# Attention product per tile of query rows, small buffers of turned probabilities, a third weight slot in the first layer, and a new memory map

## The chip, the cores and the metric

The kernel runs on one core of a Trainium2 chip. The metric is device time in microseconds, from one launch to its end. The engines that matter are TensorE (PE in the profile, and PEld for its weight loads), VectorE (DVE), ScalarE (ACT), GpSimd (POOL), and SyncE (SP), which issues the DMAs. Each engine works through its own list in order, and waits at semaphores for the others.

## What is computed

Attention with a learned bias by distance, over 4 batches of 8 heads, 576 positions and 64 values per head, and then two layers on its output of 2304 tokens by 512:

```python
scores = q @ k.T / sqrt(64) + bias          # 576 x 576 per head
attn = exp(scores - max) ; attn /= sum(attn) + 1e-9
x = attn @ v                                 # rearranged to (2304, 512)
h = maximum(x @ w1, x @ w2, x @ w3) @ w_out  # first layer, 768 wide
y = (sigmoid(h @ w_gate) * (h @ w_val)) @ w_out2   # second layer, 1536 wide
```

Everything is float32. In the layers each factor is split into a high and a low part, and three products replace one.

## The kernel before

**Bias stage.** `position_bias` makes the bias table tile by tile in DRAM; 36 stores through four buffers. Ahead of the first tile, SyncE loads the first attention units' queries, keys and values (`AttentionInputs.sync`, 928 KB a unit, `LOADS` of them).

**Attention.** A unit `u` is a pair of heads of one batch; there are 16. A unit has five tiles of query rows, and a step is one tile: tile 0 holds the last 64 rows of both heads side by side, tiles 1 to 4 hold 128 rows each, once per head. Per step TensorE makes the scores of both heads (`scores`, L598), three steps ahead; VectorE adds the bias and takes the minimum of the negated scores (`bias_and_min`, L461); ScalarE takes the exponential (L511), two steps ahead; GpSimd scales the rows (`norm`, L437), one step ahead; TensorE turns the probabilities with an identity (`turn_tile`, L568) into the banks `turn_lower`, `turn_upper` and `turn_r`. ScalarE copies the lower bank out (L520, L524), VectorE the upper one (L479, L483) and, once a unit, `turn_r` (L487), all into `at_pt`, a buffer of a whole unit's 576 query columns. There are two such buffers.

TensorE's list in a step is: scores of step s+3, the turn of step s, a piece of the product. The score banks are single, so the scores of a step wait until VectorE has read those of the step before (`biased`). The product with the values (`product`, L614) covers half a unit's columns, 288 at a time; its five blocks of keys, for two heads each, are spread over the steps by the table `PRODUCT`. Its output bank is copied out by ScalarE (`take_out`, L531), twice a unit; SyncE stores a unit's output after that, and reloads what the first layer needs as `x_raw`.

**First layer.** `Up` makes seven products of six matmuls each for a set (a pair of weight block and chunk of tokens); there are 36 sets. A weight block is prepared in a slot: GpSimd makes sums, ScalarE the high parts, VectorE the low parts. There are two slots. The chunks of tokens are prepared in the same way from `x_raw` (GpSimd L756 to L771, ScalarE L785, VectorE L791); the second to fourth chunk at the end of attention and within the first sets. The second product of the layer (L1494) takes its weights `dn_h`, `dn_l` (ScalarE L1359, VectorE L1245) and `h_h`, `h_l` (ScalarE L1363, VectorE L1250).

## Time and profile before

| | us |
|---|---|
| median of 3 runs | 1052.75 (1048.51 to 1053.44) |
| profiled execution | 1050.91 |
| its span in the trace | 1049.1 |
| TensorE busy | 978.8 (93%) |
| VectorE busy | 719.9 (69%) |
| ScalarE busy | 431.4 (41%) |
| GpSimd busy | 226.8 (22%) |

Busy time is the time in which an engine has an instruction running. Matmuls overlap, so TensorE's busy time counts a moment once, and a busy TensorE may still be at half clock. Attention takes the stretch from 66 to 321 us, the first layer's sets that from 321 to 535 us.

### The profile page before, as it was taken

How to read it: one execution, taken by the hardware profiler on the slowest of the kernel's cores; microseconds unless marked ns; L12 is line 12 of the kernel's file. 1: busy time of each engine (PE TensorE's matmuls, PEld its weight loads, DVE VectorE, ACT ScalarE, POOL GpSimd, SP SyncE). 2: the span in 40 equal slices, each digit the busy share in tenths (PEclk: the TensorE clock that was granted, in tenths of full speed). 3: DMA queues.
4: the chain of work that ended last, by engine and by line, in shares of the span. 5: the costliest groups of instructions: out<-in, count | busy, mean ns of one | idle time of the engine just before them, and what ended most of it. 6: DMA issues, size and time to landing. Idle time of an engine off the chain costs nothing.

```text
span 1049.1 us, 19735 instructions
## 1 busy us (share of the span) xinstructions
PE 978.8 (93%) x7702; PEld 840.9 (80%) x7702; DVE 719.9 (69%) x1644; ACT 431.4 (41%) x926; POOL 226.8 (22%) x349
## 2 busy tenths in 40 slices
PE   5658999999998899999989998999999999899998
PEld 2125666666657899999989997999999999788887
DVE  7956788787878797896955757877878778521210
ACT  6846777777774121111125652223242333321220
POOL 0004665556468011121010031111211110000000
PEclk9878999999999899999999999999999999899999
DMA  7850643646223013021142311412123117434221
GB/s 225 250 170 2 195 140 93 197 127 198 82 84 113 2 66 127 21 91 41 41 148 93 102 42 43 139 46 87 68 64 126 46 53 231 164 137 148 93 91 40
DMA packets 79933, 110.82 MB, mean 106 GB/s; under 512 B 8928, under 2 KB 50528, under 8 KB 79840
## 3 DMA queue, kind: packets, MB, share of 16 engines
q1 hardware_dynamic: 79840, 109.56, 32.4%
q8 instruction: 61, 1.00, 0.4%
q14 instruction: 32, 0.26, 0.1%
HBM read 67.97 MB, written 41.56 MB: 104 GB/s over the span
## 4 chain that ended last, share of the span: by engine, by line
PE 77%; DVE 12%; issue 2%; POOL 1%; DMA 1%; ACT 1%; SPq 0%; DVEq 0%; POOLq 0%; ACTq 0%
PE bank L1475 42%; PE bank L1511 14%; PE at_score L598 9%; PE bank L1494 6%; PE at_out L614 5%; DVE at_prob L461 3%; DVE at_prob_rem L461 2%; PE at_turn_lower L568 1%; DVE t_lo L791 1%; DVE u_r L1227 1%; DVE u_lo L898 1%; DMA h_raw<-scratch_h 1%; DMA ai_bias<-scratch_bias 0%; DVE at_pt L483 0%; DVE u_w L1208 0%
## 5 line engine op out<-in xcount | busy, mean ns | idle before, releaser
L1475 PE MATMUL bank<-t_hi,u_hi 128*128 128x288 f32 x1176 | 351.1, 299 | 11.7 <-DVE t_lo L791 5.6
L1475 PE MATMUL bank<-t_hi,u_lo 128*128 128x288 f32 x1176 | 349.0, 297 | 0.0
L1475 PE MATMUL bank<-t_lo,u_hi 128*128 128x288 f32 x1176 | 347.8, 296 | 0.0
L1475 PEld LDWEIGHTS bank<-t_hi,u_hi 128*128 128x128 f32 x1176 | 222.3, 189 | 14.0 <-DVE t_lo L791 6.3
L1475 PEld LDWEIGHTS bank<-t_lo,u_hi 128*128 128x128 f32 x1176 | 223.4, 190 | 0.0
L1475 PEld LDWEIGHTS bank<-t_hi,u_lo 128*128 128x128 f32 x1176 | 222.8, 189 | 0.0
L1341 ACT COPY u_p<-bank 128x288 f32<-128x288 f32 x84 | 33.3, 397 | 279.2 <-PE bank L1475 279.2
L598 PE MATMUL at_score<-ai_qkv 64*128 64x288 f32 x640 | 104.5, 446 | 22.6 <-DVE at_low L461 16.4
L461 DVE CUSTOM_DVE_ANT_0 at_prob<-at_score,ai_bias 128x576 f32<-128x576 f32 x128 | 91.8, 755 | 41.7 <-PE at_score L598 41.6
L598 PEld LDWEIGHTS at_score<-ai_qkv 64*128 64x128 f32 x640 | 59.0, 194 | 69.0 <-DVE at_low L461 47.4
L437 POOL TENSOR_SCALAR at_prob<-at_prob,at_rinv 128x576 f32<-128x576 f32 x128 | 94.2, 749 | 83.5 <-DVE at_rinv L471 83.4
L511 ACT ACTIVATE at_prob<-at_prob,at_low 128x576 f32<-128x576 f32 x128 | 98.5, 774 | 4.7 <-DVE at_low L461 4.7
L876 POOL TENSOR_TENSOR u_sums<-u_raw 128x256 f32<-128x256 f32 x21 | 16.1, 765 | 372.3 <-PE bank L1475 319.1
L614 PE MATMUL at_out<-at_pt,ai_qkv 128*64 128x288 f32 x640 | 94.8, 418 | 0.9 <-ACT attention_out L531 0.6
L1227 DVE TENSOR_TENSOR u_r<-u_tmp,u_r 128x288 f32<-128x288 f32 x192 | 92.2, 501 | 0.0
L1511 PE MATMUL bank<-dn_h,g_h 128*128 128x512 f32 x216 | 85.6, 396 | 3.4 <-DVE g_l L1260 3.4
L1260 DVE TENSOR_TENSOR g_l<-g_raw,g_h 128x768 fp32r<-128x768 f32 x36 | 32.1, 954 | 79.8 <-ACT g_h L1372 79.8
L1511 PE MATMUL bank<-dn_h,g_l 128*128 128x512 f32 x216 | 85.2, 394 | 0.0
L1511 PE MATMUL bank<-dn_l,g_h 128*128 128x512 f32 x216 | 85.2, 394 | 0.0
L1441 ACT ACTIVATE u_r<-u_r 128x288 f32<-128x288 f32 x96 | 41.1, 446 | 68.3 <-DVE u_r L1210 51.7
L1194 DVE TENSOR_TENSOR u_u<-u_p,bank 128x288 f32<-128x288 f32 x84 | 37.8, 450 | 36.2 <-PE bank L1475 36.2
L1494 PE MATMUL bank<-h_h,dn_h 128*128 128x288 f32 x192 | 57.7, 300 | 3.1 <-DVE h_l L1250 2.7
(100 smaller groups left out, 1635.6 us busy)
## 6 DMA issues: line engine op xcount, KB each, us to landing
ai_qkv<-in_qkv SPq DMA_DIRECT2D x16, 928.0 KB, 5.4
scratch_g<-u_r SPq DMA_DIRECT2D x24, 576.0 KB, 2.9
g_raw<-scratch_g SPq DMA_DIRECT2D x9, 1536.0 KB, 6.7
scratch_bias<-bias_out SPq DMA_DIRECT2D x36, 295.5 KB, 3.3
scratch_h<-u_r SPq DMA_DIRECT2D x12, 576.0 KB, 2.9
h_raw<-scratch_h SPq DMA_DIRECT2D x8, 864.0 KB, 4.5
ai_bias<-scratch_bias SPq DMA_DIRECT2D x16, 288.0 KB, 4.0
u_raw<-in_moe_w SPq DMA_DIRECT2D x36, 128.0 KB, 3.2
```

What stands on the lines that cost most here:

```text
L437: nc.gpsimd.tensor_scalar(pr, pr, rinv[:, row(i, a):row(i, a) + 1], 1.0, ALU.mult, ALU.mult).then_inc(normed, 1)
L461: nc.vector.tensor_tensor_reduce(out=probs(i, a)[r].rearrange("p (c j) -> p c j", c=2), in0=score[a][r, :, 0:HALF], in1=bias[r, n].rearran ...
L511: nc.scalar.activation(probs(i, a), probs(i, a), ACT.Exp, scale=-1.0, bias=low[:, n:n + 1], accum_out=total[:, n:n + 1]).then_inc(exped, 1)
L598: last = nc.tensor.matmul(score[a][:, half, 0:HALF], queries, k[e][rows, cols], start=True, stop=True)
L614: last = nc.tensor.matmul(outp[D * a:D * a + D, 0:HALF], v[e][:, 2 * FULL + a if n == FULL else FULL * a + n], blocks(turned_p[u % 2])[:, ...
L1194: op(u.u2[:], u.p1[n % 2][:], b, ALU.add).then_inc(u.u2_done, 1)
L1227: done = op(to[k], new[k], to[k], alu)
L1341: copy(u.p1[n % 2][:], bank[4 * (n % 2)][:, 0:HALF]).then_inc(u.p1_done, 1)
L1441: nc.scalar.activation(up2.part(c, k), up2.part(c, k), ACT.Sigmoid).then_inc(up2.gated, 1)
L1475: last = nc.tensor.matmul(to, w[:, weight, kt], t[c][:, act, kt], start=(kt == 0 and s == 0), stop=(kt == 1 and s == 2))
L1494: last = nc.tensor.matmul(bank[t % 8][:, 0:HALF], w[f][:, d * P:d * P + P], h[q % 2][:, f], start=(f == 0 and s == 0), stop=(f == KF - 1 a ...
L1511: last = nc.tensor.matmul(bank[t % 8][:], g[k % 3][:, f, at:at + P], w[f][:], start=(f == 0 and s == 0), stop=(f == KF2 - 1 and s == 2))
```

## The change

- `take_lower` and `take_upper` now fill a buffer of one step (`at_pt`, 128 columns), two of which alternate; the last keys' bank `turn_r` is copied out by ScalarE in each full step, 128 columns, and no longer by VectorE once a unit.
- `product` runs once a step, for the step before: five blocks of keys for two heads, 128 columns each (64 in tile 0). The table `PRODUCT` is gone.
- `take_out` runs once a step, two steps behind, ahead of that step's exponentials. The outputs `at_xo` have four buffers instead of two, and one store takes the place of three. At the end, ScalarE takes the last output ahead of the parts that wait for GpSimd's sums.
- Five units' inputs are loaded ahead instead of three. The memset of the padding covers four buffers.
- The first layer has three weight slots. Block 2 is prepared over two sets instead of one, and after the low parts of chunk 3. The six blocks of `dn_raw` are loaded together, late; `dn_h[5]` has a place of its own, and its parts are made before the last sets end.
- In the second layer the blocks of `dn2` are loaded and prepared at other places: two early, six in the last block, four after it (three, six and three before).

```diff
-    LOADS = 3
+    LOADS = 5
...
-    PRODUCT = {4: (0, 0, 0, 2), 0: (1, 0, 2, 5), 1: (1, 1, 0, 2), 2: (1, 1, 2, 4), 3: (1, 1, 4, 5)}
...
-    turned_p = [place(f"at_pt{e}", [P, 2, STEPS, WIDE], carried.TURNED[e]) for e in range(2)]
+    turned_p = [place(f"at_pt{e}", [P, 2, STEPS, P], carried.TURNED + 2 * STEPS * P * e) for e in range(2)]
+    xo = [place(f"at_xo{e}", [P, S], carried.XO + S * e) for e in range(XO)]
...
-        def take_r(u):
-            nc.vector.tensor_copy(turned_p[u % 2][:, 0, FULL, REM:REM + FULL * P], turn_r[:]).then_inc(taken_r, 1)
...
+                nc.scalar.copy(to[:, 0, FULL], turn_r[:, 0:P]).then_inc(taken_r, 1)
+
+        def take_out(s):
+            u, i = order[s]
+            n, to = (REM if i == 0 else P), (FULL * P if i == 0 else P * (i - 1))
+            act.wait_ge(summed, s + 1)
+            if of_unit(u, False) == s + 1 and u >= XO:
+                act.wait_ge(stored[u % XO], 16 * (u // XO))
+            nc.scalar.copy(xo[u % XO][:, to:to + n], outp[:, 0:n]).then_inc(out_done, 1)
...
+        for s in range(NS):
+            if s >= 2:
+                take_out(s - 2)
+            if s + 2 < NS:
+                exps(s + 2)
+            take_lower(s)
+            ahead.scalar(act, *order[s])
...
+        take_out(NS - 2)
+        ahead.scalar_end(act, 1, 3)
+        take_out(NS - 1)
+        ahead.scalar_end(act, 3, 6)
...
+        def product(s):
+            u, i = order[s]
+            e = u % given.LOADS
+            pe.wait_ge(taken_lower, s + 1)
+            pe.wait_ge(taken_upper, s + 1)
+            wait(pe, taken_r, full_to[s + 1])
+            wait(pe, out_done, s)
+            for n in range(STEPS):
+                for a in range(2):
+                    own = slice(REM * a, REM * a + REM) if i == 0 else slice(0, P)
+                    keys = FULL if n == FULL else n + a * STEPS
+                    last = nc.tensor.matmul(outp[D * a:D * a + D, 0:own.stop - own.start],
+                                            v[e][:, 2 * FULL + a if n == FULL else FULL * a + n],
+                                            blocks(turned_p[s % 2])[:, keys, own], start=(n == 0), stop=(n == FULL))
+            last.then_inc(summed, 1)
...
+        for s in range(NS):
+            if s + LEAD < NS:
+                scores(s + LEAD)
+            turn_tile(s)
+            if s:
+                product(s - 1)
+        product(NS - 1)
...
-    SLOTS = (40640, 44224)
+    SLOTS = ((37392, 39184), (40976, 42768), (44560, 46352))
...
-                sp.wait_ge(acts.lo_done[3], 6)
-                for f in range(4):
-                    load_dn(f)
             if i == up.N - 2:
-                up.raw_free(sp, up.N)
-                for f in (4, 5):
+                sp.wait_ge(up.prod, up.prod_of(up.last_set(up.N - 3), 6))
+                for f in range(KF):
                     load_dn(f)
...
+        pool.wait_ge(acts.lo_done[3], acts.STEPS)
         for i in range(2, up.N):
             for n in range(4):
                 up.weight_sum(pool, i, n)
...
-                for f in ((3,), (4,), (), ())[c]:
+                for f in ((3,), (4, 5), (), ())[c]:
                     dn_low(f)
                 if c == 2:
                     h_low(0, 0)
-        dn_low(5)
         h_low(0, 2)
```

TensorE's list around the last full turn of the first unit, before: a product piece of four matmuls of 288 columns between a turn and the scores, and six of them at the next step.

```order
L568 MATMUL at_turn_r<-ai_ident_52,at_prob_894 128x64 [waits at_turned_r]
...
L614 MATMUL at_out<-at_pt0_900,ai_qkv0_54 64x288 [waits at_taken_upper,at_taken_lower]
L614 MATMUL at_out<-at_pt0_900,ai_qkv0_54 64x288 x3
L598 MATMUL at_score0<-ai_qkv1_55 128x288 [waits at_biased]
...
L568 MATMUL at_turn_lower<-ai_ident_52,at_prob_rem_895 128x64 [waits at_taken_upper,at_taken_lower,at_normed]
...
L614 MATMUL at_out<-at_pt0_900,ai_qkv0_54 64x288 [waits at_taken_r]
L614 MATMUL at_out<-at_pt0_900,ai_qkv0_54 64x288 x5
```

The same place after:

```order
L551 MATMUL at_turn_r<-ai_ident_50,at_prob_899 128x64 [waits at_turned_r]
L551 MATMUL at_turn_upper<-ai_ident_50,at_prob_899 128x64
L599 MATMUL at_out<-at_pt1_906,ai_qkv0_52 64x128 [waits at_taken_r,at_out_done,at_taken_upper,at_taken_lower]
L599 MATMUL at_out<-at_pt1_906,ai_qkv0_52 64x128 x9
L584 MATMUL at_score0<-ai_qkv1_53 128x288 [waits at_biased]
...
L599 MATMUL at_out<-at_pt0_905,ai_qkv0_52 64x128 [waits at_taken_r,at_out_done,at_taken_upper,at_taken_lower]
L599 MATMUL at_out<-at_pt0_905,ai_qkv0_52 64x128 x9
```

Ten matmuls of 128 columns stand in each step, and each product waits for four semaphores.

VectorE's list at the end of the first layer's sets, before (`u_r` is the last operation of the last set):

```order
L1227 TENSOR_TENSOR u_r_880<-u_tmp_888,u_r_880 128x288 [waits u1_c21_done]
L1245 TENSOR_TENSOR dn_l_934<-dn_raw_940,dn_h_928 128x512 [waits dn_hi_done]
L1250 TENSOR_TENSOR h_l_943<-h_raw_945,h_h_941 128x576 [waits h_hi_done] x2
L1250 TENSOR_TENSOR h_l_944<-h_raw_946,h_h_942 128x576 [waits h_hi_done] x3
```

The same place after:

```order
L1209 TENSOR_TENSOR u_r_885<-u_tmp_893,u_r_885 128x288 [waits u1_c21_done]
L1232 TENSOR_TENSOR h_l_952<-h_raw_954,h_h_950 128x576 [waits h_hi_done] x2
L1232 TENSOR_TENSOR h_l_953<-h_raw_955,h_h_951 128x576 [waits h_hi_done] x3
```

The low part of the last `dn` block has moved up by two sets.

## Rows read from the trace of the kernel before

**Rows 1.** The page: span, and TensorE's busy time.

```profile
span 1049.1 us, 19735 instructions
PE 978.8 (93%) x7702; PEld 840.9 (80%) x7702; DVE 719.9 (69%) x1644; ACT 431.4 (41%) x926; POOL 226.8 (22%) x349
```

**Rows 2.** Waits of TensorE, whole span: us in total, times, longest.

```profile
PE bank L1475 <- DVE t_lo L791: 5.6, 3, 2.3
...
PE bank L1475 <- DVE u_v L1203: 3.5, 3, 2.4
...
PE bank L1494 <- DVE h_l L1250: 2.7, 1, 2.7
```

**Rows 3.** Timeline of TensorE, 196 to 211 us: start, duration, line, operation.

```profile
196.05 1.24 PE L598 MATMUL at_score<-ai_qkv 64*128 64x288 f32 x8 [0.44 <-DVE at_low L461]
...
198.93 1.24 PE L598 MATMUL at_score<-ai_qkv 64*128 64x288 f32 x8
200.41 1.68 PE L614 MATMUL at_out<-at_pt,ai_qkv 128*64 128x288 f32 x12
202.02 1.24 PE L598 MATMUL at_score<-ai_qkv 64*128 64x288 f32 x8
203.75 1.19 PE L614 MATMUL at_out<-at_pt,ai_qkv 128*64 128x288 f32 x8
204.99 1.24 PE L598 MATMUL at_score<-ai_qkv 64*128 64x288 f32 x8
...
210.83 0.51 PE L598 MATMUL at_score<-ai_qkv 64*128 64x288 f32 x2 [0.44 <-DVE at_low L461]
```

**Rows 4.** Timeline of TensorE, first and last transposes of one full turn.

```profile
203.09 0.22 PE L568 MATMUL at_turn_lower<-ai_ident,at_prob 64*128 64x64 f32 x1
...
203.59 0.22 PE L568 MATMUL at_turn_upper<-ai_ident,at_prob 64*128 64x64 f32 x1
```

**Rows 5.** The product's weight loads (least, median, most ns), from its output tile.

```profile
L614 PEld LDWEIGHTS at_out<-at_pt,ai_qkv x640: 132/137/137, 93.4 to 320.6; 128*64 128x64 f32 x160
```

**Rows 6.** Groups of ScalarE, 86 to 322 us: busy us, mean ns.

```profile
L511 ACT ACTIVATE at_prob<-at_prob,at_low 128x576 f32<-128x576 f32 x122 | 93.9, 774 | 0.0
L524 ACT COPY at_pt<-at_turn_lower 128x512 f32<-128x512 f32 x63 | 36.8, 584 | 32.8 <-PE at_turn_upper L568 32.8
...
L531 ACT COPY attention_out<-at_out 128x288 f32<-128x288 f32 x31 | 12.4, 400 | 16.7 <-PE at_out L614 16.1
...
L893 ACT CAST u_hi<-u_sums 128x512 fp32r<-128x512 f32 x4 | 2.5, 622 | 0.0
```

**Rows 7.** The chain that ended last, 184 to 194 us: start, us, what.

```profile
186.59 4.94 DMA ai_bias<-scratch_bias
```

**Rows 8.** DMA issues up to 66 us: count, KB each, median us to landing.

```profile
ai_qkv<-in_qkv SPq DMA_DIRECT2D x3, 928.0 KB, 9.0
```

**Rows 9.** Timeline of GpSimd, one of two memsets ahead of attention.

```profile
65.70 0.15 POOL L440 MEMSET at_prob_rem<- 128x64 f32 x1 [65.26 <-POOLq L60]
```

**Rows 10.** Windows: busy us and counts per engine, PEclk, DMA share, GB/s.

```profile
66.00:82.00 16.00, 9.85 (x44) 5.77 (x44) 6.22 (x19) 5.34 (x14) 2.80 (x6) 0.50 0.19 53
...
538.00:543.00 5.00, 5.00 (x26) 5.00 (x27) 0.60 (x2) 0.83 (x2) 0.00 (x0) 0.66 0.97 286
```

**Rows 11.** Timelines of three engines from attention to the first layer, by time.

```profile
321.20 0.40 PE L1475 MATMUL bank<-t_hi,u_hi 128*128 128x288 f32 x1
...
321.83 1.21 POOL L771 TENSOR_TENSOR t_sums<-x_raw,t_sums 128x288 f32<-128x288 f32 x1
...
324.18 0.40 ACT L1341 COPY u_p<-bank 128x288 f32<-128x288 f32 x1
...
326.50 0.40 PE L1475 MATMUL bank<-t_hi,u_hi 128*128 128x288 f32 x1 [0.80 <-DVE u_v L1203]
```

**Rows 12.** Timeline of VectorE at the end of the first layer's sets.

```profile
536.45 0.69 DVE L1245 TENSOR_TENSOR dn_l<-dn_raw,dn_h 128x512 fp32r<-128x512 f32 x1 [0.74 <-ACT dn_h L1359]
537.05 1.42 DVE L1250 TENSOR_TENSOR h_l<-h_raw,h_h 128x576 fp32r<-128x576 f32 x2
```

More of the change, by code:

```diff
@@ L391, in blocks, with heads, probs, column @@
+    def heads(s):
+        return range(1) if order[s][1] == 0 else range(2)
+    rows_to = [0]
+    for s in range(NS):
+        rows_to.append(rows_to[-1] + len(heads(s)))
+    full_to = [rows_to[s] - s for s in range(NS + 1)]
+    def probs(s, a):
+        u, i = order[s]
+        return prob_rem[:, u % 4, REM:REM + S] if i == 0 else prob[:, full_to[s] % FULL, a]
+    def column(s, a):
+        return 2 * (s % RING) + a
     def blocks(t):
         return t.rearrange("p a n c -> p (a n) c")
-    def step(u, i):
-        return TILES * u + i
@@ L506, in scalar @@
-    def scalar(act):
-        def exps(u, i):
-            for a in heads(i):
-                n = row(i, a)
-                act.wait_ge(biased, count_biased(u, i, 1 if i == 0 else a))
-                nc.scalar.activation(probs(i, a), probs(i, a), ACT.Exp, scale=-1.0, bias=low[:, n:n + 1],
-                                     accum_out=total[:, n:n + 1]).then_inc(exped, 1)
-        def take_lower(u, i):
-            to = turned_p[u % 2]
-            act.wait_ge(turned, step(u, i) + 1)
-            if i == 0:
-                wait(act, summed, 2 * u - 2)
-                nc.scalar.copy(blocks(to)[:, 0:STEPS, WIDE - REM:WIDE],
+                bias_and_min(s, a)
@@ new lines, in vector, with exps, take_lower @@
+            if s == 1:
+                invert(0)
+        for s in range(NS):
+            if s + 1 < NS:
+                invert(s + 1)
+            if s + LEAD < NS:
+                for a in range(2):
+                    bias_and_min(s + LEAD, a)
+            take_upper(s)
+            ahead.vector(dve, *order[s])
+    def scalar(act):
+        def exps(s):
+            for a in heads(s):
+                c = column(s, a)
+                act.wait_ge(biased, 2 * s + (2 if order[s][1] == 0 else a + 1))
+                nc.scalar.activation(probs(s, a), probs(s, a), ACT.Exp, scale=-1.0, bias=low[:, c:c + 1],
+                                     accum_out=total[:, c:c + 1]).then_inc(exped, 1)
+        def take_lower(s):
+            to = turned_p[s % 2]
+            act.wait_ge(turned, s + 1)
+            if order[s][1] == 0:
+                nc.scalar.copy(blocks(to)[:, 0:STEPS, 0:REM],
@@ L600, in scores @@
                         last.then_inc(scored, 1)
-        def product(u, half, k0, k1):
+        def product(s):
+            u, i = order[s]
             e = u % given.LOADS
-            if k0 == 0:
-                pe.wait_ge(taken_lower, step(u, 3 + half) + 1)
-                pe.wait_ge(taken_upper, step(u, 3 + half) + 1)
-                wait(pe, out_done, 2 * u + half)
-            if half == 0 and k1 == STEPS:
-                pe.wait_ge(taken_r, u + 1)
-            for n in range(k0, k1):
+            pe.wait_ge(taken_lower, s + 1)
[3 more added lines that the diff above has]
+            for n in range(STEPS):
@@ L1442, in scalar @@
         g_high(0)
-        for f in range(9, KF2):
+        for f in range(8, KF2):
             dn2_high(f)
```

394 lines of the change are left out of this document (168 added, 226 removed).

## The prediction

> **What bounds the kernel now.** I read the page first: TensorE is busy in 978.8 of 1049.1 us [rows 1], so only its idle stretches and its own work are left to change. The waits of TensorE say how little there is behind attention: 5.6 us for the low parts of the tokens, 3.5 us for VectorE's first sum of a set, 2.7 us at the start of the second product of layer one [rows 2]. Next the timeline of attention, which is a loop of 80 steps. The starts of the scores stand at 196.05, 198.93, 202.02, 204.99 and 210.83 (the last after two steps) [rows 3]: 2.88, 3.09, 2.97 and 5.84 us, so a unit of five steps takes 14.78 us. Two things make that period. In the shorter steps the scores wait for VectorE, which must have read the single score banks (the wait stands in two of the rows). In the step of 3.09 us TensorE itself is the bound: 1.48 us from the scores to the product, across a short turn, then 1.61 us for twelve matmul records. A full turn moves the product to 1.73 us behind the scores (202.02 to 203.75) [rows 3].
>
> **The product, in size.** One matmul is two records, each with its weight load. Twelve records take 1.68 us and eight take 1.19 us [rows 3], so a record of 288 columns costs 0.1225 us, and 1.61 less 12 x 0.1225 leaves 0.14 us around a piece. The change makes ten matmuls, or 20 records, of 128 columns in each step, where a step had four to twelve of 288. No row shows a product record of 128 columns. From below: the cost falls with the columns, 0.1225 x 128/288 = 0.054 us. From above: one load takes 137 ns [rows 5]; if the loads of a head don't overlap and only the two heads do, a record costs 0.0685 us. The nearest row is the turn: 18 transposes of 64 columns, each with its load, in nine pairs that start from 203.09 to 203.59 [rows 4], 62 ns a pair, 31 ns each, though a load there spans a like time. So loads do overlap, with some 4 ns over the 27 ns that scaling gives for 64 columns. I take 0.0575 us: a full product is 20 x 0.0575 + 0.14 = 1.29 us, one of tile 0 is 20 x 0.031 + 0.14 = 0.76 us.
>
> **The steps of a unit.** Short turn and full product: 1.48 + 1.29 = 2.77 us, covered by the loop with VectorE at 2.88 us; it was 3.09. Full turn and short product: 1.73 + 0.76 = 2.49, stays at 2.97 at most. The other three steps: 1.73 + 1.29 = 3.02 us, where TensorE is now the bound; they were 2.96, 2.88 and 2.88. The unit takes 2.88 + 2.97 + 9.06 = 14.91 us, 0.13 more, and 15 such units +2.0 us. By the lower bound the long steps take 2.96 and the unit loses 0.04 us, so -0.6; by the upper one 3.24, 2.99 in the first step, a unit of 15.68 and +13.5.
>
> The Trainium skill (TensorE: Matmul & The Clock Gate, Back-to-back issue gap) has a stream of load and matmul pairs at 128 columns at about 81 ns each. By that figure, as an estimate, a product would take 1.76 us and the kernel 28 us more. The transposes of this trace, pairs too, run at 31 ns each [rows 4], so for two tiles of the array side by side the trace speaks against it.
>
> **ScalarE.** Per full step it has two exponentials of 774 ns, a copy of 584 ns and now two small copies. A copy of 288 columns takes 400 ns and one of 512 takes 584 ns [rows 6], 0.82 ns a column, so 128 columns take 0.27 us, and the step sums to 1.55 + 0.58 + 0.54 = 2.67 us, plus reads of the sums, 2.9 at most, within 3.02. What is new is the order: `take_out` waits for the product's end and the next exponentials queue behind it, so they start about 1 us later than now. `norm` on GpSimd and the turn stand behind them; from the minimum to the turn there are three steps, with about 1.7 us left over. Where ScalarE also casts for layer one (0.62 us each [rows 6], 19 times), it has more than a step's work: 0 to +2 us, taken +0.8. VectorE loses 0.7 us a unit of copies; it isn't the bound there, so I count nothing.
>
> **Ahead of the loop.** Two more loads of 928 KB, issued ahead of the bias stores, in a queue where three took 9.0 us to land [rows 8]: 5 us more of DMA at 12 us, while the first stores go out. Four buffers of some 1.3 us each cover it: 0 to +3, taken +0.5. The memsets fill four times as much ahead of the first scores (0.15 us each now [rows 9]): +0.3. From 66 to 82 us the granted clock is 0.50, half of 2.4 GHz [rows 10]; the first product now falls into the second step, with the clock low: 0 to +1.3, taken +1.0. SyncE stores and reloads two or three steps earlier, so the bias table's wait (a landing of 4.94 us [rows 7], a step of 3.42 us instead of 2.97) goes: -0.45.
>
> **From attention to layer one.** GpSimd's last norm starts nine us of sums for chunk 1; they end at 321.83 + 1.21 = 323.04, then ScalarE's parts, and only at 324.18 ScalarE takes the first bank of set 0 [rows 11]. None of that moves. TensorE starts set 0 at 321.20 and resumes at 326.50 after 0.8 us [rows 11]. After the change its attention work ends some 3 us earlier (two short products instead of 32 records), so the four products that may run are done by 321, and it idles 3 us longer ahead of 324.2. That idle time costs nothing by itself, but the clock may fall: after the 2.7 us at 535 the clock of 538 to 543 us is 0.66 [rows 10], that is, 3.4 us at half speed or 1.7 us lost. The 36 matmuls from 326.50 end a link of the chain, so +1.5 (0 to +2.5).
>
> **Layer one.** The third slot lets block 2 be prepared earlier, over two sets. Of TensorE's waits there, only the last of the three for `u_v` (0.4 of 3.5 us [rows 2]) can come from that block: -0.4. Block loads, `dn` loads and the new GpSimd wait have whole sets of 5.6 us as cover. At the end of the sets VectorE stands 0.74 us for `dn_h[5]`, works 0.69 us on its low part, and only then makes `h_l`, for which TensorE has waited 2.68 us [rows 2, 12]. With that block prepared earlier, `h_l` starts at 535.7 instead of 537.05: -1.4 us. The idle time falls to about 1.3 us, and the fall of the clock there, 1.7 us, may go too. Between -1.4 and -3.1 I take -2.5. The second layer's blocks change place within covered stretches: 0.
>
> **Sum.** 2.0 + 0.8 + 0.5 + 0.3 + 1.0 - 0.45 + 1.5 - 0.4 - 2.5 = +2.75 us. On the profiled execution, 1050.91 us, that gives 1053.7. This execution is 1.8 us below the median of the runs shown, which spread over 4.9 us; I stay with 1053.7.
>
> **Rivals.** (A) Slower: each small record is bound by its load, at 0.0685 us. Price +13.5 instead of +2.0, so 1065. It decides as soon as a product takes over 1.24 us, since then the long steps pass 2.97. Against it stand the transposes. Chance 0.14. (A2) Slower still: the load of 64 columns lies beside no matmul at all. By scaling it takes 0.027 us, and a record 0.054 + 0.027 = 0.081 us; a product takes 1.76 us, the steps 3.24, 2.97 and three times 3.49, the unit 16.7 us, so +28 and 1080. The transposes, whose loads are twice as wide, would then not start 31 ns apart. Chance 0.03. The page cited above is the rule for this case. (B) Slower: ScalarE becomes the bound. Nineteen casts of about 0.62 us are 12 us; the short steps give back about 1 us a unit in the six units that have casts, so +6 to +7 instead of +0.8, and 1060. For it: the new order of `take_out`; against it: the 1.7 us of slack. Chance 0.12. (C) Faster: the low bound for the product, no clock loss at layer one, both gains at its end in full, and GpSimd's sums for chunk 3, whose load no longer waits for ScalarE's last parts, off VectorE's way: -0.6 (product) - 0.45 (bias table) + 0.3 (memsets) + 0.3 (first steps) - 0.4 - 3.1 (layer one), less up to 2.8 us of stretched VectorE operations, -6.8 us, 1044.2. Chance 0.14. (D) The third slot does nothing, since no wait of TensorE hangs on it: 0.4 us, inside my forecast.
>
> **Chances and range.** A measurement of this kernel tells about 0.5%, 5.3 us, from no change. My forecast, 1049 to 1058, has 0.57. Faster by more: (C), 0.14. Slower by more: (A), (A2), (B) and a little of the forecast's upper terms, 0.31. Within: 0.55. The range for 8 in 10 runs from 1046 to 1065: it takes in most of (B), half of (A) and part of (C).
>
> **What would show it.** In the profile after: score starts 3.02 us apart in three of five steps, without a wait for `at_low` there, and 2.88 and 2.97 in the other two; product records of 0.0575 us; the wait for the bias table gone; a PEclk below 1 at about 328 us; no wait of 2.7 us at L1494's successor. I'd be wrong if the long steps pass 3.15 us, if TensorE waits for ScalarE's copies or `norm` in units 3, 5, 8, 12, or if the bias stage grows by more than 2 us.

## The result, and the profile after

The changed kernel takes 1045.01 us (median of 10 runs, 1043.23 to 1048.70), the kernel before beside it 1052.04 us (10 runs, 1048.51 to 1053.83). The ratio is 0.9947, 95% interval 0.9928 to 0.9966: 5.6 us faster by that ratio; the two medians lie 7.0 us apart. The forecast was 1053.7 us, in a range from 1046.0 to 1065.0; the time lies below the range. The profiled execution took 1043.23 us, the lowest of the ten, so its trace shows somewhat more gain than the median does.

The page of the changed kernel opens with (compare [rows 1]):

```profile
span 1041.1 us, 21862 instructions
PE 972.9 (93%) x8662; PEld 874.2 (84%) x8662; DVE 707.7 (68%) x1628; ACT 446.0 (43%) x1038; POOL 225.3 (22%) x349
```

TensorE has 960 records more, each small, and is busy 5.9 us less. Its waits (compare [rows 2]):

```profile
PE bank L1455 <- DVE t_lo L770: 5.6, 3, 2.3
PE at_score L584 <- POOL at_prob_rem L436: 5.3, 1, 5.3
PE bank L1491 <- DVE g_l L1242: 3.4, 1, 3.4
...
PE bank L1455 <- ACT u_p L1322: 2.9, 1, 2.9
```

The wait for `u_v`, 3.5 us before, has shrunk to 1.8; one of 2.9 us for ScalarE's `u_p` is new, at the end of attention. The loop of attention, in TensorE's timeline (compare [rows 3]):

```profile
200.47 1.24 PE L584 MATMUL at_score<-ai_qkv 64*128 64x288 f32 x8
...
201.95 1.31 PE L599 MATMUL at_out<-at_pt,ai_qkv 128*64 128x128 f32 x20
203.35 1.24 PE L584 MATMUL at_score<-ai_qkv 64*128 64x288 f32 x8
...
205.08 0.80 PE L599 MATMUL at_out<-at_pt,ai_qkv 128*64 128x64 f32 x20
206.32 1.24 PE L584 MATMUL at_score<-ai_qkv 64*128 64x288 f32 x8 [0.44 <-DVE at_low L459]
...
208.05 1.31 PE L599 MATMUL at_out<-at_pt,ai_qkv 128*64 128x128 f32 x20
209.29 1.24 PE L584 MATMUL at_score<-ai_qkv 64*128 64x288 f32 x8
...
211.02 1.31 PE L599 MATMUL at_out<-at_pt,ai_qkv 128*64 128x128 f32 x20
212.26 1.24 PE L584 MATMUL at_score<-ai_qkv 64*128 64x288 f32 x8
```

The starts of the scores lie 2.88, 2.97, 2.97 and 2.97 us apart, and a unit takes 14.76 us (14.78 before). From the product to the next scores it is 1.24 us (208.05 to 209.29).

To find where the time went I cut the span at starts that both kernels have. One trace of each doesn't do, as some stretches vary from one execution to the next, so the table has two of each (the second from the runs `b_again` and `a_again` below). Us from start to start:

| stretch | before | changed | difference of the means | forecast |
|---|---|---|---|---|
| start to first scores | 66.04, 67.26 | 68.07, 66.86 | +0.8 | +0.8 |
| to last scores | 240.03, 239.66 | 240.01, 240.01 | +0.2 | +3.35 |
| to set 5 of layer one | 53.94, 54.51 | 50.45, 52.37 | -2.8 | +1.5 |
| to set 9 | 23.10, 23.10 | 22.36, 22.35 | -0.7 | -0.4 |
| to set 35 | 145.60, 145.60 | 144.63, 144.63 | -1.0 | 0 |
| to layer two | 87.52, 87.56 | 83.63, 83.58 | -3.9 | -2.5 |
| to second down product | 279.23, 279.23 | 277.50, 278.88 | -1.0 | 0 |
| to its last matmul | 150.12, 150.04 | 150.90, 152.41 | +1.6 | 0 |

(Sets are numbered from 0.) Two stretches hold most of the miss: attention, where the cost that I forecast didn't come, and the way from attention into layer one, which I had with the wrong sign.

Within attention, the first six steps take 22.8 us in all four traces, the 70 behind them 208.2 and 207.8 us before and 207.6 in both traces of the changed kernel, and the last three 9.0 us before and 9.6 after. The repeat lacks the step of 3.4 us in which VectorE waited for the bias table in the first trace of the kernel before, and so do both traces of the changed one.

### The profile page after: what moved, and what is told of

It reads as the page before. It is cut to its first block, busy times and chain, and to the rows that moved or that the text cites. A ratio compares the mean times of both kernels' runs of the same rounds, so it can differ in the third digit from the quotient of the medians.

```text
span 1041.1 us, 21862 instructions
## 1 busy us (share of the span) xinstructions
PE 972.9 (93%) x8662; PEld 874.2 (84%) x8662; DVE 707.7 (68%) x1628; ACT 446.0 (43%) x1038; POOL 225.3 (22%) x349
## 4 chain that ended last, share of the span: by engine, by line
PE 82%; DVE 8%; issue 1%; POOL 1%; ACT 0%; DVEq 0%; POOLq 0%
PE bank L1455 43%; PE bank L1491 15%; PE at_score L584 10%; PE bank L1474 7%; PE at_out L599 5%; DVE at_prob L459 5%; PE at_turn_lower L551 2%; DVE t_lo L770 1%; DVE u_r L1209 1%; PE at_turn_upper L551 0%; DVE at_prob_rem L459 0%; POOL at_prob L432 0%; PE at_turn_r L551 0%; POOL t_sums L745 0%; POOL t_sums L750 0%
## 5 line engine op out<-in xcount | busy, mean ns | idle before, releaser
L599 PE MATMUL at_out<-at_pt,ai_qkv 128*64 128x128 f32 (+1 forms) x1600 | 97.2, 268 | 0.8 <-ACT at_xo L520 0.5
L584 PEld LDWEIGHTS at_score<-ai_qkv 64*128 64x128 f32 x640 | 58.8, 194 | 44.4 <-DVE at_low L459 22.1
L599 PEld LDWEIGHTS at_out<-at_pt,ai_qkv 128*64 128x64 f32 x1600 | 79.4, 137 | 6.5 <-issue 1.1
L1176 DVE TENSOR_TENSOR u_u<-u_p,bank 128x288 f32<-128x288 f32 x84 | 37.8, 450 | 34.9 <-PE bank L1455 34.9
```

The costliest lines, as they stand in the source:

```text
L584: last = nc.tensor.matmul(score[a][:, half, 0:HALF], queries, k[e][rows, cols], start=True, stop=True)
L599: last = nc.tensor.matmul(outp[D * a:D * a + D, 0:own.stop - own.start], v[e][:, 2 * FULL + a if n == FULL else FULL * a + n], blocks(turn ...
L1176: op(u.u2[:], u.p1[n % 2][:], b, ALU.add).then_inc(u.u2_done, 1)
```

## The experiments

**The two kernels again.** First: what of a trace repeats.

> The changed kernel once more, nothing altered: what of its trace repeats. If the order of the work keeps TensorE's clock up behind attention, the granted clock is 1.00 from 340 us on again and the set starts from n = 3 on stay within 0.3 us of 343.62, 351.58, 358.54. If that was luck of one execution, a slice with PEclk below 1 stands between 335 and 360 us or at the start of a down product, and the span is 1 to 3 us longer. Spacing of the layers' matmuls should repeat at 132.2 ns (133.1 for chunk 0) and the score starts should be 68.1 and 308.1 us. Ratio to the kernel before 0.9947.

> The kernel before once more, nothing altered. If the clock falls of its trace at 340 to 345, 350 to 355 and 538 to 543 us come from its order of work, they stand there again, set 5 starts at about 360 us and the first product of layer one at 534.3 us. If they are chance, one or more is missing and the time falls by 1 to 2 us for each. Spacing of all matmuls of both layers 133.33 ns.

`a_again`: 1045.46 us (12 runs, 1043.78 to 1048.37), ratio 0.9952 (0.9936 to 0.9968). `b_again`: 1052.27 us, one run. These are windows: length, busy us and count of five engines (PE, PEld, DVE, ACT, POOL), PEclk, DMA share, GB/s. Of the kernel before:

```profile
340.00:345.00 5.00, 4.68 (x23) 4.69 (x24) 3.90 (x8) 0.73 (x2) 0.81 (x1) 0.66 0.01 3
352.50:357.50 5.00, 5.00 (x31) 5.00 (x31) 2.77 (x7) 0.40 (x1) 0.00 (x0) 0.76 0.00 2
535.00:542.50 7.50, 4.82 (x26) 4.62 (x25) 2.73 (x5) 0.95 (x2) 0.00 (x0) 0.78 0.78 241
```

Of the changed kernel:

```profile
325.00:330.00 5.00, 3.58 (x14) 3.23 (x15) 3.23 (x7) 2.35 (x4) 4.84 (x5) 0.66 0.46 182
340.00:345.00 5.00, 3.38 (x26) 3.15 (x25) 4.49 (x10) 0.39 (x2) 0.00 (x0) 1.00 0.00 0
352.50:357.50 5.00, 4.90 (x38) 4.66 (x36) 4.30 (x9) 0.40 (x1) 0.00 (x0) 1.00 0.00 0
535.00:542.50 7.50, 7.50 (x58) 7.50 (x58) 2.64 (x3) 2.90 (x7) 1.68 (x2) 1.00 0.65 193
```

Of its repeat, `a_again`:

```profile
325.00:330.00 5.00, 4.79 (x18) 4.44 (x19) 3.41 (x7) 1.15 (x3) 4.76 (x6) 0.50 0.18 72
340.00:345.00 5.00, 4.39 (x33) 4.15 (x32) 4.49 (x11) 1.22 (x3) 0.00 (x0) 1.00 0.00 0
352.50:357.50 5.00, 5.00 (x29) 5.00 (x29) 3.31 (x7) 0.00 (x0) 0.00 (x0) 0.70 0.00 0
535.00:542.50 7.50, 7.50 (x59) 7.50 (x58) 2.12 (x3) 2.72 (x6) 0.92 (x2) 1.00 0.73 221
```

A fall is a stretch at 1.2 instead of 2.4 GHz. `b_again` has all three falls of the kernel before again, at 343, 353 and 540 us, so there they belong to its order of work. In the changed kernel the one at 325 is in every trace that leaves this place as it is (each time behind TensorE's idle 2.9 us for `u_p`); those at 340 and 538 are in no trace that leaves theirs; the one at 352 comes in some executions only, and costs 1.5 to 1.9 us (set 5 at 50.45 or at 52.37). So the first trace flatters the change by the fall at 352, and the expectation that set 5 would stay where it was missed. In all, the changed kernel has no less time at half clock: its mean granted clock is 0.979 over its 10 runs and 0.978 over the 12 of `a_again`, that of the kernel before 0.979 over the 29 runs beside `a_again`. So its gain isn't fewer falls in all; what counts is where they stand.

**Addresses.** In the table each set of layer one takes 0.04 us less (144.63 instead of 145.60 us over 26 sets, 5.56 instead of 5.60 each), although nothing in a set has changed but places. I moved places alone.

> The kernel before, with every buffer from word 40640 on moved up by 16 words (64 bytes): weight slots of layer one, their raw blocks, the second slot of layer two, h, dn and the ninth block of dn2 move, the parts of the tokens (t_hi, t_lo) don't. Order and work unchanged. Theory (addresses): the matmuls of layer one, whose weights and tokens now differ by 16 words, start 132.2 ns apart instead of 133.33, and so in layer two for the odd weight blocks only (even ones stay at 133.33); 0.045 us a set, so layer one ends 1.5 us earlier, layer two takes about 1 us less, in all -2.5 us (ratio 0.9976). Rival: the shorter spacing comes from the third slot or the order of work, and nothing changes (ratio 1.000, 133.33 everywhere).

```diff
-        return self.nc.alloc_sbuf_tensor_at(name, shape, dt, offset=self.first + 4 * at)
+        return self.nc.alloc_sbuf_tensor_at(name, shape, dt, offset=self.first + 4 * at + (64 if at >= 40640 else 0))
```

> The changed kernel with every buffer from word 26960 on moved up by 48 words (192 bytes), but not the third and fourth dn2 block: weight slots, tokens' parts, dn and h all stand at multiples of 64 words again, as in the kernel before. Order and work unchanged. Theory (addresses): layers one and two go back to 133.33 ns (1.1 and 1.7 us longer), the second down product from 230.9 to about 227 ns (2.3 to 2.6 us shorter); in all about 0 to +0.5 us against the changed kernel. Rival (order or slots set the spacing): 132.2 and 230.9 ns stay.

```diff
-        return self.nc.alloc_sbuf_tensor_at(name, shape, dt, offset=self.first + 4 * at)
+        return self.nc.alloc_sbuf_tensor_at(name, shape, dt, offset=self.first + 4 * at + (192 if at >= 26960 and at not in (27008, 27520, 28032) else 0))
```

From one start to the next, in ns:

| | before | b_shift16 | changed | a_res0 |
|---|---|---|---|---|
| layer one | 133.33 | 132.2 | 132.2 (chunk 0: 133.1) | 133.33 |
| layer two, even / odd blocks | 133.33 / 133.33 | 133.3 / 132.2 | 132.2 (chunk 0: 133.1) | 133.33 |
| second down product | 226.7, blocks 8 to 10 230 to 232 | 226.7, blocks 8 to 10 230 to 233 | 228 to 234, by block | 226.7, blocks 6 to 8 230 to 232 |

The address theory holds in both directions, to the block. The windows show it too, in TensorE's counts; of the kernel before and of `b_shift16`:

```profile
400.00:500.00 100.00, 100.00 (x752) 100.00 (x751) 79.44 (x183) 16.52 (x38) 15.68 (x20) 1.00 0.21 67
```

```profile
400.00:500.00 100.00, 100.00 (x759) 100.00 (x758) 80.12 (x185) 16.52 (x38) 15.71 (x20) 1.00 0.21 67
```

In the time it hardly shows. `b_shift16` takes 1049.76 us (12 runs, 1045.02 to 1053.95), ratio 1.0005 (0.9984 to 1.0026); the expected -2.5 us (0.9976) lies outside the interval. Its one trace, of an execution of 1045.58 us, has the gain in both layers (-1.2 us from set 9 to set 35, -1.1 us in layer two); it also lacks the fall at 894 us that the kernel before has in the second down product, which takes 147.5 us there instead of 150.1. Over all its runs the gain is offset by more time at half clock: the 12 runs have a mean granted clock of 0.9754, the 29 of the kernel before beside them 0.9785. In those 29 runs the time goes with the clock (correlation -0.91, 0.6 us for each 0.001), and by that line `b_shift16` is 2.2 us faster at equal clock, as an estimate. Whether moving buffers causes the extra falls or chance does, no run tells. `a_res0` takes 1045.78 us, ratio 0.9963 (0.9948 to 0.9978), 0.3 us above `a_again` by the medians and 1.2 by the ratios, where 0 to 0.5 was expected and the intervals overlap: the new places shorten the layers and lengthen the second down product by about as much.

**The load of chunk 3, `dn_h[5]`, the third slot, and the first loads.** Four undone parts, one each.

> The changed kernel, but the load of the fourth chunk's tokens waits again for the low parts of chunk 1, as before. Theory (the gain behind attention comes from GpSimd's sums for chunk 3, which share time with VectorE's operations): those sums end about 341 us instead of 339.7 (38.1 in the repeat), VectorE's operations in sets 1 and 2 are stretched longer, TensorE's gap inside set 2 ahead of its sixth product grows from 0.8 to 1.8 us to about 2.5, the clock falls to 0.5 right after it, and set 3 starts 36.5 us behind the last scores instead of 35.5 to 35.9, set 4 at 45.5 instead of 43.9. Rival (the gain comes from somewhere else, say the order of take_out): set 3 stays at 35.5 to 35.9 and set 4 at 43.9.

```diff
         sp.wait_ge(self.carried.x_stored[3], 16 * 4)
+        sp.wait_ge(self.acts.lo_done[1], 6)
         self.load_x(sp, 3, 0, 4)
```

> The changed kernel, but dn_h[5] and its low part are made again behind the layer's last set, as before. Theory: TensorE's wait for h_l at the start of the first down product goes from 1.3 us back to about 2.7, and the clock falls again behind it (a slice of 0.5 at 535 to 540 us), so from the layer's end to the end of the first down product it takes 81 us instead of 77.9. If only the wait comes back and no fall, 79.3. Rival (the gain there comes from the spacing of the matmuls or the new places of the buffers): 77.9 stays.

```diff
-                for f in ((3,), (4, 5), (), ())[c]:
+                for f in ((3,), (4,), (), ())[c]:
...
         h_high(0, 4)
+        dn_high(5)
```

> The changed kernel with two weight slots in turn in layer one (the third only for the last block, so that nothing else moves), and block 2's parts all prepared in one set, as before. Theory: set 7 to set 8 takes 6.2 us instead of 5.55, and no other set changes: +0.6 us. Rival: the third slot also keeps VectorE clear in sets 4 to 6 (block 2's parts spread over two sets), so set 5 or 6 starts later by another 0.5 us or more; or it does nothing at all.

```diff
-        if i >= self.SLOTS:
-            eng.wait_ge(self.prod, self.prod_of(self.last_set(i - self.SLOTS), 6))
+        if i >= 2:
+            eng.wait_ge(self.prod, self.prod_of(self.last_set(i - 2), 6))
...
+    def slot(self, i):
+        return i % 2 if i < self.N - 1 or self.SLOTS == 2 else 2
```

> The changed kernel with three loads of q, k and v ahead of the bias stage instead of five; the other two follow once the first product is made. Theory: the two extra loads hold the first bias stores; without them the first scores come 0.5 to 1 us earlier (three traces of before have 66.0, 67.3 and 66.4 us, three of the changed kernel 68.1, 66.9 and 67.2), so 66.3 to 66.8, and the time falls by about 0.7 us. Rival: the four bias buffers cover them and the first scores stay at 66.9 to 68.1.

```diff
-        for u in range(self.LOADS):
+        for u in range(3):
             self.load(sp, u)
...
+            if u == 0:
+                sp.wait_ge(summed, 1)
+                given.load(sp, 3)
+                given.load(sp, 4)
```

`a_dn5late` (1047.28 us, ratio 0.9963, 0.9946 to 0.9979): the first down product, from its first matmul to layer two's, takes 81.0 us instead of 78.0 (before 81.9), and the median is 1.8 to 2.3 us above that of the changed kernel. TensorE's wait there, of the changed kernel and of this one:

```profile
PE bank L1474 <- DVE h_l L1232: 1.3, 1, 1.3
```

```profile
PE bank L1478 <- DVE h_l L1232: 2.7, 1, 2.7
```

The fall is back as well, at 538 to 542 us. So wait (1.4) and fall (1.6) together are 3.0 of the 3.9 us gained there; the spacing of 576 matmuls at 132.6 instead of 133.3 ns is 0.4 more, and 0.5 is not assigned.

`a_slots2` (1045.61 us, ratio 0.9952, 0.9931 to 0.9972): set 7 to set 8 takes 6.2 us, as in the kernel before, instead of 5.56, and no other set moves. Of this, 0.4 us is the wait for `u_v` in that stretch, which the kernel before has too and the changed one doesn't. The third slot is worth 0.6 us by the traces; the times don't tell it from nothing.

`a_loads3` (1044.52 us, 6 runs, 1041.24 to 1046.89; ratio 0.9938, 0.9916 to 0.9960): the first scores start at 65.84 us. Ten traces of kernels with the start of the changed one have them at 66.9 to 68.8, 68.1 in the mean; four with that of before at 66.0 to 67.7, 66.9 in the mean. The direction fits, the size of the two extra loads is 1 to 2 us by the traces, and the times alone don't tell it from nothing.

`a_x3late` (1045.17 us, ratio 0.9945, 0.9922 to 0.9969) moved nothing that matters. Set 3 started 36.2 and set 4 44.2 us behind the last scores, but GpSimd's sums for chunk 3 ended 31.5 us behind them, as without the edit. It was no test of the theory: the sums began only 0.3 us later, so the wait that I put back is all but met by then.

**From attention to layer one.** Behind the last scores, sets 1 to 4 start at 22.1, 27.7, 36.5 and 45.5 us before, at 22.5 to 23.2, 28.1 to 29.5, 35.5 to 35.9 and 43.5 to 43.9 us after. So up to set 2 the change is slower, by 0.3 to 1.8 us; then it overtakes. Three edits:

> The changed kernel, with 20 matmuls more of 288 columns (2.7 us, results thrown away) in TensorE's idle 3 us of set 0, ahead of its fifth product. They keep it busy, so the fall of the clock at 325 us should go. Theory (VectorE sets the time of set 3, so a fall in sets 0 and 1 is hidden): sets 1 and 2 start about 1 to 1.5 us earlier (21.8 and 27.5 us behind the last scores instead of 23.2 and 29.4), the gap inside set 2 ahead of its sixth product grows from 0.8 to over 2 us, and set 3 comes no earlier than 35.3 us; if that longer gap brings a fall at 341 us, as in the kernel before, sets 3 and 4 come later, 36.5 and 45.5 us. Rival (my forecast's reading: the fall at 325 is on the path, 1.5 us): set 3 starts at 34.2 us and the kernel is 1.5 us faster.

```diff
+        def fill(to, count):
+            for m in range(count):
+                nc.tensor.matmul(to, t_hi[0][:, 0, 0][:, 0:P], t_hi[0][:, 0, 0], start=True, stop=True)
...
+                    inside = ({(0, 4): 20}, {})[layer].get((n, k), 0)
+                    if inside:
+                        if n == 0:
+                            ended.bank(pe, 4)
...
+                        fill(bank[4 * ((n + 1) % 2)][:, 0:HALF], inside)
                     pe.wait_ge((u.p1_done, u.v_done, u.c22_done)[k - 4], n + 1)
```

> The kernel before, with 16 matmuls more of 288 columns (2.1 us, results thrown away) in TensorE's gap inside set 2, ahead of its sixth product. Theory (half of what the change gains behind attention is the fall of the clock at 341 us that no longer comes): no fall at 341, set 3 at 35.8 to 36.7 us behind the last scores instead of 36.5 to 37.4, set 4 at 43.9 to 44.6 instead of 45.5 to 46.2; the rest, 0.4 to 0.8 us, is VectorE's lag and stays. Rival: set 4 stays at 45.5, so it is VectorE and not the clock that delays it.

```diff
+                    if (layer, n, k) == (0, 2, 5):
+                        wait_consumed(pe, u, n - 1, 0)
+                        fill(bank[4][:, 0:HALF], 16)
                     pe.wait_ge((u.p1_done, u.v_done, u.c22_done)[k - 4], n + 1)
```

> The changed kernel, but the load of the fourth chunk's tokens waits for the first set of layer one, so that GpSimd's sums for it end about 34.7 us behind the last scores, as before (31.5 in the changed kernel; the first try, a_x3late, moved them only to 31.5 again). Theory (those sums stretch VectorE's operations in sets 1 and 2): the sixth product of set 2 starts at 34.3 to 35 us behind the last scores instead of 33.8 to 34.2, the clock falls behind it, set 3 starts at 36.5 and set 4 at 45.5 us instead of 35.5 and 43.9, and the kernel is 1.5 to 2 us slower than the changed one. Rival (the sums cost nothing): sets 3 and 4 stay.

```diff
         sp.wait_ge(self.carried.x_stored[3], 16 * 4)
+        sp.wait_ge(self.up.prod, 7)
         self.load_x(sp, 3, 0, 4)
```

| behind the last scores, us | set 2 | set 3 | set 4 | clock falls at |
|---|---|---|---|---|
| before, b_again | 27.7, 27.8 | 36.5, 37.4 | 45.5, 46.2 | 341, 352 |
| changed, a_again | 28.1, 29.5 | 35.5, 35.9 | 43.5, 43.9 | 325, (352) |
| a_fill0 | 27.5 | 35.5 | 43.4 | 352 |
| b_fill2 | 27.6 | 35.9 | 43.9 | 354 |
| a_x3later | 30.1 | 39.7 | 47.7 | 329, 346 |

`a_fill0` (1047.05 us, ratio 0.9956, 0.9938 to 0.9975): without the fall at 325, set 2 comes 0.6 to 2 us earlier, set 3 only 0 to 0.4 us. The fall that I had forecast is real, but VectorE sets the time of set 3, and TensorE waits for it the longer: the wait for `u_v` inside set 2 is 2.1 us, and still no fall follows it.

```profile
PE bank L1470 <- DVE u_v L1185: 3.1, 2, 2.1
```

```profile
342.50:345.00 2.50, 2.11 (x16) 2.11 (x17) 2.11 (x6) 0.00 (x0) 0.00 (x0) 1.00 0.00 0
```

`b_fill2` (1048.92 us, 10 runs, 1043.72 to 1053.79; ratio 0.9976, 0.9945 to 1.0007, so the times alone don't settle a gain): with TensorE kept busy in that gap, the kernel before has no fall at 341, and its sets 3 and 4 come where the changed kernel has them. What TensorE waited for there, before and then with the filling (idle time in brackets):

```profile
340.31 0.40 PE L1475 MATMUL bank<-t_hi,u_hi 128*128 128x288 f32 x1 [2.37 <-DVE u_v L1203]
```

```profile
343.19 0.40 PE L1482 MATMUL bank<-t_hi,u_hi 128*128 128x288 f32 x1 [0.27 <-DVE u_v L1203]
```

So the gain of 1.6 to 2.7 us at set 4 is mostly one fall of the clock that no longer comes. In the changed kernel TensorE idles in that gap only 1.62 or 0.61 us:

```profile
341.92 0.40 PE L1455 MATMUL bank<-t_hi,u_hi 128*128 128x288 f32 x1 [1.62 <-DVE u_v L1185]
```

```profile
341.09 0.40 PE L1455 MATMUL bank<-t_hi,u_hi 128*128 128x288 f32 x1 [0.61 <-DVE u_v L1185]
```

Two things make the gap shorter. TensorE comes to it later, the more so after a long fall at 325; and the product that waits for VectorE's `u_v` starts 33.8 or 34.2 us behind the last scores instead of 34.2 or 34.9. The first isn't needed: in `a_fill0` TensorE is on time again (set 2 at 27.5 us, 27.7 in the kernel before), idles 2.14 us, and the clock stays up. The traces with the fall idle 2.37 (before), 2.94 (`b_again`) and 2.44 us (`a_x3later`, below). The length of the gap alone doesn't decide everywhere, as the fall at 352 follows an idle time of 2.25 us in each trace of the table and is missing in some.

`a_x3later` (1048.62 us, ratio 0.9980, 0.9958 to 1.0002) overshot: the sums ended 37.2 us behind the last scores, 2.4 us later than in the kernel before. But it shows how they act. GpSimd's first sum of chunk 3, and VectorE's operations beside the sums:

```profile
338.76 1.74 POOL L735 TENSOR_TENSOR t_one<-x_raw 128x576 f32<-128x576 f32 x1 [4.95 <-DMA x_raw<-scratch_x]
...
342.73 1.36 DVE L770 TENSOR_TENSOR t_lo<-t_one,t_hi 128x576 fp32r<-128x576 f32 x1
344.01 1.36 DVE L770 TENSOR_TENSOR t_lo<-x_raw,t_hi 128x576 fp32r<-128x576 f32 x1
```

The same two operations in the changed kernel, where the sums end at 339.66 us:

```profile
338.91 1.36 DVE L770 TENSOR_TENSOR t_lo<-t_one,t_hi 128x576 fp32r<-128x576 f32 x1
340.19 0.75 DVE L770 TENSOR_TENSOR t_lo<-x_raw,t_hi 128x576 fp32r<-128x576 f32 x1
```

Beside GpSimd the operation takes 1.36 us, alone 0.75. The Trainium skill (GPSIMD Engine Reference, 1. Specifications) says that the two engines share their interfaces to SBUF, and that a VectorE instruction with two inputs in SBUF contends; these rows agree. In `a_x3later` TensorE then idles 2.44 us in set 2 although it comes there late (set 2 at 30.1 us), and the fall is back, at 346 us:

```profile
346.35 0.61 PE L1456 MATMUL bank<-t_hi,u_hi 128*128 128x288 f32 x1 [2.44 <-DVE u_v L1186]
```

The kernel is some 3 us slower than the changed one. So a load that comes too late undoes the gain; that the time it had in the kernel before (sums ended 34.8 us behind the last scores) is already too late, isn't shown. The lag of VectorE that I expected `b_fill2` to keep, 0.4 to 0.8 us, is 0 to 0.4 us at sets 3 and 4; what it comes from, I didn't separate.

**The product.**

> The changed kernel with one of the five blocks of keys multiplied twice in each product: 24 records instead of 20 (the output then counts that block twice). If TensorE bounds the long steps and a record costs 0.055 us, a product takes 1.46 us and the three long steps of a unit 3.19 us instead of 2.97; if a record were 0.0685, 3.24. If something else bounds them (VectorE or ScalarE), they grow by less than 0.22.

> The changed kernel with one of the five blocks of keys left out of each product: 16 records (the output lacks that block). If TensorE bounds the long steps, they fall from 2.97 to about 2.88 us, where VectorE's loop takes over (2.75 by TensorE alone); a unit takes 14.4 to 14.5 us instead of 14.76 and attention ends 4 us earlier. If VectorE or ScalarE bound them at 2.97, they stay at 2.97.

```diff
-            for n in range(STEPS):
+            for n in (0, 1, 2, 3, 3, 4):
```

(for `a_prod4`, `(0, 1, 2, 4)`). `a_prod6` multiplies one of the five blocks of keys twice, `a_prod4` leaves one out; one run of each. `a_prod6`, 1053.14 us:

```profile
171.87 1.24 PE L584 MATMUL at_score<-ai_qkv 64*128 64x288 f32 x8
...
173.60 1.53 PE L599 MATMUL at_out<-at_pt,ai_qkv 128*64 128x128 f32 x24
175.06 1.24 PE L584 MATMUL at_score<-ai_qkv 64*128 64x288 f32 x8
```

`a_prod4`, 1042.64 us:

```profile
178.70 1.24 PE L584 MATMUL at_score<-ai_qkv 64*128 64x288 f32 x8
...
180.44 1.09 PE L599 MATMUL at_out<-at_pt,ai_qkv 128*64 128x128 f32 x16
181.59 1.24 PE L584 MATMUL at_score<-ai_qkv 64*128 64x288 f32 x8
...
184.47 1.24 PE L584 MATMUL at_score<-ai_qkv 64*128 64x288 f32 x8
```

With four records more the long steps take 3.19 us, 0.22 more, so a record costs 0.055 us and each is on the path. With four fewer they take 2.88 or 2.89, and attention ends 3.1 us sooner (236.9 instead of 240.0 from first to last scores; 4 us were expected): TensorE bounds the steps at 2.97, and VectorE's loop stands 0.09 us below. The Trainium skill (TensorE: Matmul & The Clock Gate, Back-to-back issue gap) gives N / 2.4 + 2.5 ns for a matmul by itself, 55.8 ns at 128 columns, and 81 ns in a stream of load and matmul pairs. Here the records of the two heads start in pairs, 7 ns apart, and a pair follows a pair after 109 ns (in the product at 208.05 us above): 54.5 ns a record in the mean, near the first figure, but 109 ns from one record of a head to its next, more than both.

**A version that beats both.** The findings together: three first loads, the map amended, and matmuls whose results are thrown away where TensorE idles and the clock used to fall.

> A version to beat both: the changed kernel with three loads of q, k and v ahead of the bias stage, and with matmuls whose results are thrown away in TensorE's known idle stretches: behind the bias stage (3.4 us), between the first scores (1.2 us each, four times), in sets 0, 2, 4, 5 of layer one, at the fourth and fifth set of layer two, and ahead of the second down product (2.7 us). Theory: each removed fall of the clock gives back what the half speed cost: the first five steps take 2.97 instead of 3.93 us (-4 to -5 us), the fall at 635 us -1.4, the one at 888 us -2 to -3, those at 325 and 352 us 0 to -1.5; with the loads (-1.5) about 1036 us, ratio 0.986. Rival: a busy TensorE in those places doesn't bring the clock up, or the steps are bound by VectorE at 3.9 us anyway; then 1043 to 1045.

```diff
+            wait_flushed(pe, TILES - ACCS)
+            for n in range(8):
+                nc.tensor.matmul(acc[TILES % ACCS][0:BLK, 0, 0:512], heads, u[:, 0:512], start=True, stop=True)
...
+        def fill():
+            for half in range(2):
+                for a in range(2):
+                    rows = slice(D * a, D * a + D)
+                    nc.tensor.matmul((outp, turn_r)[a][:, 0:HALF], q_rem[0][rows], k[0][rows, 0:HALF], start=True, stop=True)
...
+            if s < 2:
+                fill()
...
+            ahead_of = ({4: 14, 5: 6}, {3: 13, 4: 16})[layer].get(n, 0)
+            if ahead_of:
+                wait_consumed(pe, u, n - 2, 0)
+                fill(bank[4 * (n % 2)][:, 0:HALF], ahead_of)
```

> The better version again, with two amendments. The matmuls behind the bias stage are 4 instead of 8: those took 7.0 us for an idle time of 4.8 and held the first scores back to 68.9 us; expected 65.9 us, so -3. And the places of the second down product's blocks and of its tokens are at multiples of 64 words again (226.7 ns a matmul instead of 230.9, -2.6 us) while the weight slots of the layers stay 16 words off (132.2 ns), for all four chunks (-0.3 us). In all 1036.7 - 5.9 = 1030.8 us, ratio 0.981. Rival: with 3.4 us of them instead of 7 the clock falls again ahead of the first scores, and the first steps take 3.9 us: then 1035.

```diff
-            for n in range(8):
+            for n in range(4):
...
+    def moved(self, name, at):
+        if name.startswith("dn2_"):
+            return at + (80 if 48176 <= at < 49200 else 112 if 40976 <= at < 43200 else 48 if at >= 29328 else 0)
+        return at + (64 if at >= 37392 else 48 if at >= 26960 else 0)
```

`a_warm_all`: 1036.71 us (4 runs, 1035.85 to 1037.43), ratio 0.9862 (0.9817 to 0.9907), mean granted clock 1.00. `a_warm2`: 1031.31 us (4 runs, 1030.22 to 1031.70), ratio 0.9798 (0.9774 to 0.9822). Against the changed kernel that is 14 us. The first steps of attention in `a_warm2`:

```profile
74.18 1.24 PE L591 MATMUL at_score<-ai_qkv 64*128 64x288 f32 x8 [0.67 <-DVE at_low L466]
...
77.06 1.24 PE L591 MATMUL at_score<-ai_qkv 64*128 64x288 f32 x8 [0.67 <-DVE at_low L466]
...
79.94 1.24 PE L591 MATMUL at_score<-ai_qkv 64*128 64x288 f32 x8 [0.31 <-DVE at_low L466]
```

Behind two steps of 3.35 and 3.23 us they take 2.88 us each, where both kernels take 3.93. The first six steps take 18.3 us instead of 22.8, and from first to last scores it is 235.0 us instead of 240.0, so the slow clock had cost 4.5 to 5 us there. The stretch from layer two to the second down product falls to 276.0 us, and the second down product from 150.9 or more to 146.8 us, by address and clock. The first scores still start at 67.6 us and not at 65.9 as expected. The four matmuls don't hold them: they end at 65.6 us, and the scores wait for GpSimd's memset, which follows ScalarE's last copy of the bias stage. That copy ends at 65.7 us here and at 64.0 in `a_loads3`; the bias stage itself took longer in this execution.

## Why the prediction missed, point by point

- **Ahead of the loop** (+0.5 for the loads, +0.3 for the memsets): measured +0.8 in the pairs, +1.2 over all traces. About right; the loads' share isn't told from nothing by the times.
- **The product and the steps of a unit** (+2.0). Right that TensorE becomes the bound of three steps in five; the record was mis-sized, 0.0575 us where it is 0.055, the lower of my two bounds. The long steps take 2.97, not 3.02, and the unit loses nothing. I had put a surcharge of 4 ns on the scaled cost because of the transposes; the scaling alone was right. Rivals A and A2, which hung on dearer records, are out by `a_prod6`.
- **ScalarE's casts** (+0.8) and the **cold first steps** (+1.0). Both failed. The first six steps take 22.8 us in both kernels: ahead of the sixth to eighth scores TensorE waited 0.8 to 1.2 us for VectorE before, and the first products go into that time. I had costed a new piece of work in a stretch whose waits I hadn't listed. The 70 steps behind them, with twelve of ScalarE's fourteen casts, take no longer than before (207.6 us), and only the last three grow, by 0.55 us, whose cause isn't separated. Rival B is out as well.
- **The bias table's wait** (-0.45): it was in one trace of the kernel before and not in its repeat, so this term was worth 0.45 or nothing, by chance of the execution.
- **From attention to layer one** (+1.5): this step failed most, with -2.8 up to set 5, of which some 0.8 us in the mean of the two traces is the first one's missing fall at 352. TensorE went idle and its clock fell where I said. But I put that fall on the path (its matmuls "end a link of the chain"), and `a_fill0` shows it hidden behind VectorE: without it set 3 comes 0 to 0.4 us earlier, not 1.5. And I looked at no other gap of TensorE there. The kernel before has a fall behind the gap in set 2 in each trace; in the changed kernel that gap is shorter and the fall is gone, and `b_fill2` shows that this one fall carries most of the gain. Rival C had GpSimd's sums out of VectorE's way; `a_x3later` bears out that sums which run beside VectorE's operations stretch them and bring the fall back, but only for sums later than those of the kernel before. How much of the shorter gap comes from them, and how much from the later TensorE, stays open.
- **Third slot** (-0.4): 0.6 by the trace of `a_slots2`, with the wait of 0.4 us where I had it. Right, a little small.
- **The end of layer one** (-2.5): -3.9. The mechanism was right, wait and fall (3.0 us by `a_dn5late`), and with 3.1 I had the right upper end and took a value below it; 0.4 is the matmuls' spacing, 0.5 is not assigned.
- **Second layer** (0), and the sets of layer one: missed a term altogether. Places change the spacing of matmuls: -1.0 in the sets of layer one, -1.7 in layer two (partly taken back by one fall), about +2 in the second down product. I had read the new memory map for conflicts and order only.

Much of it was in rival C: 1044.2 us, chance 0.14. That its figure lies so near the measured one is in part luck, since it has neither the fall in set 2 nor the spacing. The error was less in any single price than in three terms of +0.8 to +2.0 taken as costs (product, first steps, clock) where the row beside them, the lower bound or a wait, spoke for none.

## What to carry to other kernels

Where an engine waits now and then, first list its waits in the stretch: added work that falls into one is free, and a clock fall ahead of one may be free too. Ask for each gap of TensorE whether the change shortens or lengthens it, since a fall of the clock may come or go with it, and fill a gap that can't go with matmuls nobody reads. When buffers move, measure matmul spacing per buffer before and after. And take two or three traces of each kernel before a difference of 2 us is explained.

## What the runs showed of the hardware that was not expected

- Start to start, matmuls of 288 columns take 133.33 ns with weights and tokens at multiples of 64 words, and 132.2 ns with the weights moved by 16 words; those of 512 columns take 226.7 ns, and up to 234 in the mean of a block with other places. One block of the second down product that stands 32 words off also slows the two that follow (231.9, 231.4, 230.0 ns). Which rule of addresses is behind it stays open.
- TensorE's clock at its lower level, from 65 to 87 us and in three to five falls of 3.4 to 6.9 us later on, costs the changed kernel some 8 to 13 us, as an estimate: by the stretches of `a_warm2` 4.5 to 5 in the first steps, 0 to 2 up to set 5, 1.5 to 2.9 in layer two and, less 2.6 for the addresses, 1.5 to 3 in the second down product. Matmuls with no use kept it up. The same kernel has a fall in one execution and not in the next (at 352 us, 1.5 to 1.9 us), which is a good part of its spread of 5 us: over 22 runs of the changed kernel the time goes with the mean granted clock (correlation -0.82), over the 29 of the kernel before too (-0.91).
